# A tile of expert 0 for batch 0 alone, multiplied between the last routing steps, in an attention and mixture-of-experts kernel

## The edit

Expert 0 gets a slot tile more, laid ahead of its others: its tokens of batch 0 go to the first tile and those of batch 1 to the second (`first_shift` moves the row numbers; what does not fit goes to an overflow path, which is not entered unless an expert has too many tokens). ScalarE splits expert 0's weights within the last pair of heads, GpSimd makes the low part of w1 between its scatters, and VectorE that of w2. The first tile is loaded when batch 0's six scatters have landed, and TensorE has its matmuls between the last steps of attention and routing. For expert 0 the token tile is the stationary operand of the first product and 512 columns of w1 move: the relu rows come out token by token and are transposed on TensorE before they are split. The second tile follows when batch 1 has been scattered. Dummy multiplies that ran ahead of expert 0 are gone, and the loop over the experts begins at expert 1.

```diff
-            sp.wait_ge(s.x_scattered, 16 * NT)
-            load_slots(0)
-            with sp.Fori(1, E) as e:
+            sp.wait_ge(s.w1_lo_ready, FT)
+            sp.dma_start(w1_raw[:], w1_rows[:, 1, :, :]).then_inc(s.w1_loaded, 16)
+            sp.wait_ge(s.x_scattered, 16 * NT // B)
+            sp.dma_start(slots[:, 1, :], slot_rows[:, 1, :]).then_inc(s.slots_loaded, 16)
+            sp.wait_ge(s.w2_lo_ready, FT)
+            sp.dma_start(w2_raw[:], w2_rows[:, 1, :, :]).then_inc(s.w2_loaded, 16)
+            sp.wait_ge(s.slots_T, ST)
+            sp.wait_ge(s.meta_ready, 1)
+            load_slots(1)
+            with sp.Fori(2, E) as e:
                 load_next(e)
...
-                                          in_=x_tok[:, t, :], in_offset=None).then_inc(s.x_scattered, 16)
-
-            gp.wait_ge(s.zeroed, 32 * (PAIRS - 2))
-            for u in range(2 * B):
+                                          in_=x_tok[:, t, :], in_offset=None)\
+                        .then_inc((s.x0_scattered, s.x_scattered)[u // 2], 16)
+
+            def first_w1_low(c):
+                gp.wait_ge(s.w1_hi_ready, c + 1)
+                cols = slice(c * P, (c + 1) * P)
+                gp.tensor_tensor(w1_lo[:, :, cols], w1_raw[:, :, cols], w1_hi[:, :, cols].bitcast(fp32),
+                                 ALU.subtract).then_inc(s.w1_lo_ready, 1)
+
+            gp.wait_ge(s.zeroed, 32 * (PAIRS - 2) + 16)
+            gp.wait_ge(s.parts_h0, (PAIRS - 1) * PARTS)
+            gp.wait_ge(s.parts_h1, (PAIRS - 1) * PARTS)
+            dispatch_half(0)
+            for c in range(3):
+                first_w1_low(c)
+            dispatch_half(1)
+            for c in range(3, FT):
+                first_w1_low(c)
+            for u in range(2, 2 * B):
                 dispatch_half(u)
...
+            def first_w1_high(c):
+                if c == 0:
+                    act.wait_ge(s.w1_loaded, 16)
+                act.activation(w1_hi[:, :, c * P:(c + 1) * P], w1_raw[:, :, c * P:(c + 1) * P],
+                               ACT.Copy).then_inc(s.w1_hi_ready, 1)
+
+            def first_w2_high(c):
+                if c == 0:
+                    act.wait_ge(s.w2_loaded, 16)
+                act.activation(w2_hi[:, c, :], w2_raw[:, c, :], ACT.Copy).then_inc(s.w2_hi_ready, 1)
...
+                    if weights and t < FT:
+                        first_w1_high(t)
+                    elif weights:
+                        first_w2_high(t - FT)
...
+            pair(PAIRS - 1, 1, nxt=False, weights=True)
+
+            def first_slots_high(st):
+                act.wait_ge(s.slots_T, st + 1)
+                act.activation(xd_hi[:, :, st * P:(st + 1) * P], prep_ps.rearrange("p (c m) -> p c m", c=KC),
+                               ACT.Copy).then_inc(s.xd_hi_ready, 1)
+
+            def first_relu(st, half):
+                act.wait_ge(s.h_ready, (st * 2 + half + 1) * (KC // ST))
+                if st > 0:
+                    act.wait_ge(s.first_hT, st * 2 - 1 + half)
+                act.activation(h_tok[:, half * DM:(half + 1) * DM], h_ps[half], ACT.Relu).then_inc(s.first_relu, 1)
+
+            def first_h_high(st, half):
+                act.wait_ge(s.first_hT, st * 2 + half + 1)
+                act.activation(h_hi[:, half * KC:(half + 1) * KC, st * P:(st + 1) * P],
+                               pT_ps[half].rearrange("p (c m) -> p c m", c=KC), ACT.Copy).then_inc(s.h_hi_ready, KC // ST)
+
             pT1_copy(PAIRS - 1, TILES - 2, True)
+            first_slots_high(0)
             pT1_copy(PAIRS - 1, TILES - 1, True)
             xT_copy(PAIRS - 1, 0)
+            for c in range(TILES - FT, FT):
+                first_w2_high(c)
             gate_exps(2 * B - 2)
             xT_copy(PAIRS - 1, 1)
-
-            def w1_high(e, first=False):
+            gate_exps(2 * B - 1)
+            for st in range(ST):
+                if st > 0:
+                    first_slots_high(st)
+                for half in range(2):
+                    first_relu(st, half)
+                for half in range(2):
+                    first_h_high(st, half)
+
...
             def route_rows(u):
 
                 t = slice(u * JH, (u + 1) * JH)
+                ve.tensor_scalar(row_e[:, t], top_e[:, t], float(E), float(CP), ALU.add, ALU.mult)
+                chain(ve.tensor_scalar(shift[:, t], top_e[:, t], -float(E),
+                                       first_shift[:, 0:1] if u // 2 else -float(P), ALU.is_equal, ALU.mult))
+                chain(ve.tensor_tensor(row_e[:, t], row_e[:, t], spare_less[:, t], ALU.subtract))
+                chain(ve.tensor_tensor(row_e[:, t], row_e[:, t], shift[:, t], ALU.add))
                 ve.wait_ge(s.pos_ready, u + 1)
                 chain(ve.tensor_tensor(pos_e[:, t], pos_ps[u][:, 0:JH * E].rearrange("p (t e) -> p t e", e=E),
                                        onehot[:, t], ALU.mult))
-                ve.tensor_scalar(row_e[:, t], top_e[:, t], float(E), float(CP), ALU.add, ALU.mult)
+                if u == 1:
+
+                    ve.tensor_scalar(first_shift[:], pos_ps[u][:, JH * E:JH * E + 1], -1.0, -float(P), ALU.mult, ALU.max)
...
+            def first_slots_low(st):
+                ve.wait_ge(s.xd_hi_ready, st + 1)
+                ve.tensor_tensor(xd_lo[:, :, st * P:(st + 1) * P], prep_ps.rearrange("p (c m) -> p c m", c=KC),
+                                 xd_hi[:, :, st * P:(st + 1) * P].bitcast(fp32), ALU.subtract).then_inc(s.xd_lo_ready, 1)
+
+            def first_w2_low(c):
+                ve.wait_ge(s.w2_hi_ready, c + 1)
+                ve.tensor_tensor(w2_lo[:, c, :], w2_raw[:, c, :], w2_hi[:, c, :].bitcast(fp32),
+                                 ALU.subtract).then_inc(s.w2_lo_ready, 1)
+
+            def first_h_low(st, half):
+                ve.wait_ge(s.h_hi_ready, (st * 2 + half + 1) * (KC // ST))
+                hi = h_hi[:, half * KC:(half + 1) * KC, st * P:(st + 1) * P]
+                ve.tensor_tensor(h_lo[:, half * KC:(half + 1) * KC, st * P:(st + 1) * P],
+                                 pT_ps[half].rearrange("p (c m) -> p c m", c=KC), hi.bitcast(fp32),
+                                 ALU.subtract).then_inc(s.h_lo_ready, KC // ST)
+
             pT0_copy(PAIRS - 1, TILES - 2, True)
+            first_slots_low(0)
             pT0_copy(PAIRS - 1, TILES - 1, True)
             sums(PAIRS - 1, 1)
+            for c in range(TILES - FT):
+                first_w2_low(c)
             tail(PAIRS - 1, 0, meanwhile=lambda: route_expert(2 * B - 2))
             ve.wait_ge(s.tail_read, PAIRS * 2 - 1)
             route_rows(2 * B - 2)
@@ -829,13 +947,22 @@
             ve.wait_ge(s.tail_read, PAIRS * 2)
             route_rows(2 * B - 1)
             totals()
-            ve.wait_ge(s.parts_h0, (PAIRS - 1) * PARTS)
-            ve.wait_ge(s.parts_h1, (PAIRS - 1) * PARTS)
-            ve.wait_ge(s.masks_h0, (PAIRS - 1) * MASKS0)
-            ve.wait_ge(s.masks_h1, (PAIRS - 1) * MASKS1)
-            w1_low(0)
-
-            def scale_y(e, st, first=False):
+            for half in range(2):
+                first_w2_low(TILES - FT + half * 2)
+                first_w2_low(TILES - FT + half * 2 + 1)
+                first_h_low(0, half)
+
...
+            def scale_first():
+                ve.wait_ge(s.y_ready, 1)
+                ve.tensor_scalar(y_out[:, 0, :], y_ps[0], slot_first[:, DM + 1:ROW], None,
+                                 ALU.mult).then_inc(s.y_scaled, 1)
+
+            first_slots_low(1)
+            scale_first()
+            for half in range(2):
+                first_h_low(1, half)
+
...
+            w1_low(1)
+            slots_low(1)
+            ve.wait_ge(s.meta_ready, 1)
+            scale_y(0, 1)
+            first_product(1)
+            with ve.Fori(2, E) as e:
...
+            def first_slots_T(st):
+
+                rows = (slot_first[:], slots[:, 1, :])[st]
+                pe.wait_ge((s.first_slot_loaded, s.slots_loaded)[st], 16)
+                if st == 0:
+                    pe.wait_ge(s.tail_read, PAIRS * 2 - 2)
+                for c in range(KC):
+                    last = pe.transpose(prep_ps[:, c * P:(c + 1) * P], rows[:, c * P:(c + 1) * P], ident[:])
+                last.then_inc(s.slots_T, 1)
+
+            def first_part(st, k0, k1):
+
+                tok = slice(st * P, (st + 1) * P)
+                for k in range(k0, k1):
+                    half, term, c = k // (3 * KC), k // KC % 3, k % KC
+                    xt, wt = ((xd_hi, w1_hi), (xd_hi, w1_lo), (xd_lo, w1_hi))[term]
+                    if k == 0:
+                        pe.wait_ge(s.xd_lo_ready, st + 1)
+                        if st == 0:
+                            pe.wait_ge(s.exp_done, PAIRS * TILES - 1)
+                            pe.wait_ge(s.w1_lo_ready, FT)
+                    if k % (3 * KC) == 0 and st > 0:
+                        pe.wait_ge(s.first_relu, st * 2 - 1 + half)
```

(169 more changed lines are left out.)

16 lines of the change are left out of this document (5 added, 11 removed).

## The program it belongs to

```python
def _attn_ref(q, k, v, proj):                  # q, k, v: (2, 8, 768, 64); proj: (64, 6)
    q_bucket, k_bucket = ...                   # 6 sign bits of q @ proj, of k @ proj
    mask = q_bucket[:, :, :, None] == k_bucket[:, :, None, :]
    scores = np.where(mask, scale * q @ k.T, -1e9)
    attn = softmax(scores)
    return attn @ v                            # -> x: (1536 tokens, 512)

def _moe_ref(x, w_gate, w1, w2, capacity):     # 8 experts, F = 1024, capacity 384
    logits = x @ w_gate
    expert_idx = np.argmax(logits, axis=1)
    gate_w = softmax(logits)[token, expert_idx]
    # the tokens of an expert take its slots in order of tokens, up to capacity
    h = np.maximum(np.einsum('ecd,edf->ecf', disp, w1), 0.0)
    y = np.einsum('ecf,efd->ecd', h, w2)
    out[i] = gate_w[i] * y[expert_idx[i], pos[i]]      # for the tokens kept
```

## The kernel as it stood

| | us |
|---|---|
| time, median of 3 runs (lowest, highest) | 478.96 (477.74, 479.72) |
| time of the profiled execution | 479.79 |
| its span in the profile | 477.9 |
| PE busy | 452.7 (95%) |
| DVE busy | 339.9 (71%) |
| ACT busy | 266.2 (56%) |
| POOL busy | 69.2 (14%) |

### Its profile

One profiled execution on the slowest core, in us unless ns is written; L12 is line 12 of the kernel. 1 busy time (PEld: TensorE's weight loads), 2 busy tenths in 40 slices (PEclk: granted clock), 3 DMA queues, 4 the chain that ended last, 5 costly groups with the idle time before them and its releaser, 6 DMA issues.

```text
span 477.9 us, 8670 instructions
## 1 busy us (share of the span) xinstructions
PE 452.7 (95%) x2922; PEld 352.2 (74%) x2923; DVE 339.9 (71%) x705; ACT 266.2 (56%) x556; POOL 69.2 (14%) x82
## 2 busy tenths in 40 slices
PE   5889999999999999989998689999999999999995
PEld 3566677677777677657665349898989898989894
DVE  4986877878778777797874746676767686868551
ACT  4866757657566576565754415464646463737340
POOL 7400202002020020110220320000101101010101
PEclk9999999999999999999999879999999999999999
DMA  6676377766776699546551171939392929393400
GB/s 132 134 155 158 75 152 229 165 151 183 167 232 145 144 348 199 169 94 150 194 190 67 68 252 77 308 123 339 94 349 85 361 76 353 90 343 102 158 4 30
DMA packets 58387, 81.82 MB, mean 171 GB/s; under 512 B 29319, under 2 KB 32375, under 8 KB 58360
## 3 DMA queue, kind: packets, MB, share of 16 engines
q1 hardware_dynamic: 54264, 74.77, 54.6%
q0 software_dynamic: 2240, 6.31, 3.4%
q10 hardware_dynamic: 1856, 0.40, 0.4%
HBM read 47.24 MB, written 16.81 MB: 134 GB/s over the span
## 4 chain that ended last, share of the span: by engine, by line
PE 83%; DVE 6%; DMA 3%; SPq 3%; ACT 1%; issue 1%; POOL 1%; POOLq 0%; ACTq 0%; DVEq 0%
PE score_ps L1118 19%; PE score_ps L1133 19%; PE pv_ps L995 13%; PE score_ps L967 13%; PE pT_ps L980 12%; SPq L269 2%; DVE one_negmax L685 2%; PE prep_ps L909 2%; PE prep_ps L1012 1%; PE pT_ps L1103 1%; PE prep_ps L1013 1%; DVE split L652 1%; PE prep_ps L930 1%; DVE probsT L698 1%; SPq L273 1%
## 5 line engine op out<-in xcount | busy, mean ns | idle before, releaser
L685 DVE TENSOR_REDUCE one_negmax<-score_ps 128x1 f32<-128x768 f32 x96 | 91.3, 951 | 18.3 <-PE score_ps L967 17.9
L491 ACT ACTIVATE probs<-score_ps,exp_coef 128x768 f32<-128x768 f32 x96 | 95.5, 994 | 4.8 <-DVE exp_coef L688 3.9
L503 ACT ACTIVATE probsT<-pT_ps 128x384 f32<-128x384 f32 x96 | 47.4, 493 | 83.0 <-PE pT_ps L980 82.7
L980 PEld LDWEIGHTS pT_ps<-ident,probs 128*128 128x128 f32 x576 | 64.5, 140 | 35.1 <-issue 24.9
L980 PE MATMUL pT_ps<-ident,probs 128*128 128x128 f32 x576 | 81.2, 277 | 5.1 <-DVE probsT L698 5.0
L995 PE MATMUL pv_ps<-probsT,v_in 128*64 128x384 f32 x384 | 72.5, 499 | 0.7 <-ACT xT_half L511 0.7
L698 DVE COPY probsT<-pT_ps 128x384 f32<-128x384 f32 x96 | 53.2, 554 | 21.8 <-PE pT_ps L980 20.6
L967 PE MATMUL score_ps<-hi_mask 128*128 128x384 f32 x192 | 57.6, 381 | 2.6 <-ACT probs L491 0.8
L588 ACT ACTIVATE w_hi<-w_raw 128x512 fp32r<-128x512 f32 x64 | 39.9, 624 | 35.1 <-PE score_ps L1133 35.1
L410 POOL TENSOR_TENSOR whole<-split 128x384 f32<-128x384 f32 x28 | 28.1, 1002 | 167.3 <-DVE split L652 167.3
L1133 PE MATMUL score_ps<-w_hi,h_hi 128*128 128x512 f32 x128 | 51.0, 399 | 0.0
(11 more groups left out here) (129 smaller groups left out, 621.4 us busy)
## 6 DMA issues: line engine op xcount, KB each, us to landing
w_raw<-in_moe_w SPq DMA_DIRECT2D x16, 2048.0 KB, 8.5
lo_hi<-split SPq DMA_DIRECT2D x29, 384.0 KB, 7.0
dispatch<-zero_row SPq DMA_DIRECT2D x6, 1028.0 KB, 6.1
hi_mask<-split SPq DMA_DIRECT2D x14, 384.0 KB, 6.9
slots<-dispatch SPq DMA_DIRECT2D x8, 514.0 KB, 3.7
q_in<-in_q SPq DMA_DIRECT2D x32, 96.0 KB, 3.1
v_in<-in_v SPq DMA_DIRECT2D x8, 384.0 KB, 3.4
out_moe<-zero_row SPq DMA_DIRECT2D x6, 512.0 KB, 6.3
```

The lines of the kernel that those rows point to most:

```text
L491: act.activation(probs[:, t % NP, :].rearrange("p (a c) -> p a c", a=2), score_ps[t % 2][:, :, 0:HALF], ACT.Exp, bias=exp_coef[:, t, 1:2], ...
L503: act.activation(probsT[:, j // JH, h, JH:J, (j % JH) * P:(j % JH + 1) * P], pT_ps[1][:, 0:HALF].rearrange("p (a c) -> p a c", a=JH), ACT. ...
L685: ve.tensor_reduce(one_negmax[:, t, 1:2], score_ps[t % 2][:, :, 0:HALF], AX.XY, ALU.max, negate=True).then_inc(s.max_done, 1)
L980: last = pe.transpose(pT_ps[bank_n][:, a * P:(a + 1) * P], probs[:, t % NP, kt * P:(kt + 1) * P], ident[:])
```

## A guess before measuring

TensorE's wait for the routing was taken as the bound: filling it saves about 10 us, against 0.5 us in the last attention pair and up to 2 us of clock, giving 469.5 us, 80% range 467 to 473 us.

## Measured

Slower: a run takes 0.57% more time than it did.

The changed kernel takes 480.81 us (median of 7 runs, 478.26 to 482.86) where the kernel before takes 478.18 us (median of 7, 477.74 to 479.72): a ratio of 1.0057, 95% interval 1.0036 to 1.0079. It is 0.6% slower; 469.5 us had been predicted.

The account below looks back on a forecast made before the run.

Parts of the forecast that it names:

- the saving at 10 us: TensorE between attention and expert 1: half of expert 0 fills the routing wait, expert 1 starts near 300 us instead of 310.16.
- 0.5 predicted: Last routing: longer row arithmetic and positions behind nine matmuls lengthen it by some 0.5 us.
- the load of half the slots: Slot load behind the last scatter, 3.76 us before: half the load may save as much as the routing gains, some 0.5 us.
- near 254 predicted: Batch 0's first slots, behind its scatter: should arrive near 254 us even with three weight subtractions ahead of its second half.
- 282 had been predicted: Expert 0's first tile on TensorE: two products, 11.2 us, plus about 2 us of transposes and splits, done near 282 us.
- 0.5 us in the last attention pair: Last attention pair: a cost of 0.5 us, as ScalarE now also splits weights there.
- The second term mis-sized: the clock: TensorE's granted clock: a cost of up to 2 us if it falls in the new holes.
- The losing case: Before the last routing: late weight work and batch 0 slots stall TensorE, over 10 us, then about 482 us; slower, chance 0.03.

## Afterwards

### Why the prediction was wrong

**What held.** The prediction moved half of expert 0 into the time in which TensorE waited for the last routing, and put the saving at 10 us. Three executions of the changed kernel were traced, at 478.26 us (the quickest of seven), 480.98 and 481.37 us. In the quickest the way from the end of attention to expert 1 fell from 41.7 to 31.7 us: 10.0. The smaller terms held as well: the way from the end of attention to the last scatter's landing grew from 10.8 to 11.4 us (0.5 predicted), the load of half the slots took 2.73 us where the whole took 3.76, and batch 0's slots were asked for at 250.9 us and took 2.7 us to land (near 254 predicted). The first tile was done at 289.5 us where 282 had been predicted, late by the longer pair ahead of it, but 1.4 us before the second tile's slots landed.

**The step that failed: "0.5 us in the last attention pair".** The prediction counted only ScalarE's added splits there; for GpSimd's eight subtractions in the same pair it put down nothing, and gave no reason. The pair became 8.3 us longer, and 6.9 us of it is gone when the subtractions are left out: VectorE stands still while GpSimd subtracts. An operation on 128x3 elements took 4.37 us, one on 128x2 elements 3.30 us, where they take 0.16, and both ended within 0.04 us of the end of a back-to-back series of GpSimd's subtractions. VectorE's coefficient is what ScalarE's exponential waits for, and its copies free the banks that TensorE writes, so the whole pair stood.

**This is the main cause, and runs show it.** Eight subtractions alone, put into the kernel before, cost 9.5 us (488.93 against 479.44 us). With all the work of the change and the subtractions placed behind VectorE's coefficients, the kernel took 473.24 us, a ratio of 0.9877 to the kernel before where the change as made has 1.0057: about 1.8% by placement only (8.6 us by these ratios, 7.6 us from median to median, 480.81 to 473.24). Without the subtractions (the product took the high part of w1 twice) it took 472.4 us. ScalarE's splits and the longer row arithmetic stayed in the last two, and attention ended only 1.0 to 1.4 us later than before; six matmuls of expert 0, 1.8 us, lie in that stretch as well. So little is left for ScalarE's splits, as predicted, though their share was not measured apart.

**Which operations stop.** Beside the subtractions these stopped: a TENSOR_SCALAR from SBUF to SBUF, and a TENSOR_TENSOR and a SCALAR_TENSOR_TENSOR with two SBUF inputs. Not every operation on SBUF did: with a wait between the subtractions RECIPROCAL ran its 0.23 us beside one, and TENSOR_REDUCE kept its 0.18 us beside an addition of GpSimd (below). The maximum over PSUM ran its 0.96 us through the same subtractions. The Trainium skill describes this in "SBUF — State Buffer", section "Who interferes with whom": a VectorE instruction with two SBUF inputs contends with a GpSimd instruction that reads SBUF, as do modes that tensor_scalar can enter, and the second one to issue blocks fully until the first is finished. The trace agrees on which ones stop. It differs from that page of the Trainium skill on the length: the stop lasted not for one subtraction (1.25 us) but to the end of the whole back-to-back series, and the measurement decides here. With a semaphore wait between two subtractions the stops fell to 1.58 (the end of a scatter and one subtraction), 1.25, 1.16, 1.03 and 0.73 us, and attention ended 2.7 us earlier (274.1 against 276.8 us).

**It could have been read ahead.** The kernel before has GpSimd subtract-sized work too, single additions of 1.0 us. Its GpSimd timeline at 200 us, and then VectorE's:

```profile
200.08 1.01 POOL L410 TENSOR_TENSOR whole<-split 128x384 f32<-128x384 f32 x1 [2.38 <-DVE split L652]
```

```profile
200.43 0.18 DVE L750 TENSOR_REDUCE neg_top<-logit 128x3 f32<-128x24 f32 x1
200.64 0.49 DVE L751 TENSOR_TENSOR shifted<-logit,neg_top 128x24 f32<-128x24 f32 x1
201.16 0.18 DVE L755 SCALAR_TENSOR_TENSOR cand<-shifted,e_minus 128x24 f32<-128x24 f32 x1
```

`shifted` has a median of 0.19 us in the kernel before; this one took 0.49 and ended at 201.13, with the addition's end at 201.09. `neg_top`, with one SBUF input, was not held. The short stop was no single case: beside 20 of the kernel's 28 additions VectorE's coefficient `exp_coef` took 0.20 to 0.27 us in place of 0.16 and ended within 0.03 us of the addition. The stops were short, since each addition stood alone and VectorE came late in it. The change put GpSimd's work into series of three and four.

**The second term mis-sized: the clock.** The prediction allowed "up to 2 us" for TensorE's clock outside its sum. In the quickest execution it cost nothing at the second tile; in the two others both products of that tile ran at a granted clock of 0.77 to 0.80 (partly at 1.2 GHz, partly at 2.4) and took 7.40 us instead of 5.85 (the first) and 5.98 instead of 4.43 (18 of the second's 24 matmuls): 3.1 us. Ahead of it TensorE had 5.2 us of work in 8 (285 to 293 us in the quick one). So the 10 us are 7 in these two, the pair's 8 us stand against them, and the kernel comes out some 1 us slower in these traces. The medians say 2.6 us; the profiled execution of the kernel before was itself 1.6 us above its median, which is about what is left. The loss does not hang on the stops: with the subtractions left out the first product took 7.18 us, and with them placed behind the coefficients 18 matmuls of the second took 5.99 us. Why one execution keeps the clock and another does not was not settled.

**The losing case was named, with another cause.** The prediction's way to a slower kernel was the added weight work and batch 0's slots coming late, so that TensorE stalls before the last routing. It did stall there, but TensorE's largest wait in the pair, 7.4 us in all where it had been 1.2, was for VectorE's copies of the transposed probabilities; it waited there neither for weights nor for the slots.

### What to carry to other kernels

An engine with a low busy share is not free: before work is moved to GpSimd, see which of VectorE's operations lie beside it, and whether they read PSUM, which went on here, or SBUF with both inputs or as a TENSOR_SCALAR, which stopped. Look in the trace of the kernel before for small VectorE operations that are a few times their median and end together with a GpSimd operation. If the work has to go to GpSimd, hang each piece on a semaphore that falls just ahead of VectorE's work on PSUM, and do not let pieces follow each other back to back.

### What the runs showed of the hardware

- VectorE's blocked operation waits for the end of a back-to-back series of GpSimd operations: 4.37 us beside the end of a scatter and three subtractions, 3.30 us beside four (of which one had run), 4.61 us beside five. A wait between GpSimd's operations lets it in after one.
- GpSimd's scatters (0.96 us each) stop VectorE too, but fewer operations: with the subtractions left out, two TENSOR_SCALARs of 128x3 took 0.34 us each and ended within 0.03 us of a scatter's end, while in the changed kernel a TENSOR_TENSOR with two SBUF inputs kept its 0.18 us beside one (277.81 us).
- A stop of VectorE can cost more than its length, as TensorE's clock can fall behind it: with the subtractions alone in the kernel before, 7.4 us of stops put off the end of the attention by 9.9 us, and the granted clock was 0.57 in the 7.6 us behind the second stop. In the changed kernel it was 0.50, the level of 1.2 GHz, from 246.4 to 249.5 us, after TensorE had waited 5.3 us for VectorE; there 7.3 us of stops cost the 6.9 us that come back without the subtractions.
- A GpSimd subtraction of 128x512 elements took 1.24 to 1.29 us, and 1.0 us with the same tile as both inputs; VectorE's own on the same shape took 0.69.
